# Gated attention scan: gate preparation in units of three chunks inside the chunk loop instead of in a stage ahead of it

## The edit

Three chunks form a unit; there are 8 units. The gates are loaded by unit into double buffers. Unit 0 is prepared ahead of the loop; unit w (1 to 7) is prepared during three chunks of the loop, spread over ScalarE, VectorE and TensorE between the chunk's own work. The log magnitude is now ln(re) + 0.5 ln(1 + tan^2) from the tangent that the angle needs anyway. The tables of ScalarE are changed twice in each unit. One PSUM bank, psP, serves the log sums, the angle sums and the transposed carries one after the other. The state's decays no longer come from matmuls: single rows of the log gates and of the decays are moved by DMA into a tile of three partitions, multiplied, and transposed. All loops over chunks are unrolled. GpSimd no longer takes part in the preparation. Of the diff, the removed lines of the TensorE and VectorE streams are left out, as they stand in the kernel above.

```diff
+    re_t = [sb(f"re{i}", [P, UC, DM]) for i in range(2)]
+    im_t = [sb(f"im{i}", [P, UC, DM]) for i in range(2)]
+    wk = sb("wk", [P, UC, DM])
+    vk = sb("vk", [P, UC, DM])
+    turns = sb("turns", [P, DM])
+    frac = [sb(f"frac{i}", [P, UC, DM]) for i in range(2)]
+    cos = [sb(f"cos{i}", [P, UC, DM]) for i in range(2)]
+    sin = [sb(f"sin{i}", [P, UC, DM]) for i in range(2)]
+    decay = [sb(f"decay{i}", [P, UC, 2, DM]) for i in range(2)]
...
-    psTh = [ps[:, b] for b in range(B)]
-    psG = [ps[:, B + b] for b in range(B)]
-    psL = ps[:, 0]
+    psP = ps[:, 0]
...
+            def load_decay(w):
+                par = w % 2
+                if w >= 2:
+                    sp.wait_ge(l_sum, UC * (w - 2) + UC)
+                    sp.wait_ge(gl_in, 16 * (w - 1))
+                sp.dma_start(re_t[par][:].rearrange("p u n -> p (u n)"), unit(a_re, w)).then_inc(re_in[par], 16)
+                if w >= 2:
+                    sp.wait_ge(th_sum, UC * (w - 2) + UC)
+                sp.dma_start(im_t[par][:].rearrange("p u n -> p (u n)"), unit(a_im, w)).then_inc(im_in[par], 16)
+
...
+            def logr_rows(w):
+
+                f = g_first(w)
+                sp.wait_ge(logr_ok, w + 1)
+                if w:
+                    sp.wait_ge(g_pre, w)
+                sp.dma_start(g_rows[0:UC - f, 2], re_t[w % 2][0:1, f:UC]).then_inc(gl_in, 16)
+
+            def decay_rows(w):
+
+                f = g_first(w)
+                sp.wait_ge(e_ok, UC * w + UC)
+                if not f:
+                    sp.dma_start(g_rows[0:1, 0], decay[1 - w % 2][P - 1:P, UC - 1, 0]).then_inc(ge_in, 16)
+                sp.dma_start(g_rows[1 - f:UC - f, 0], decay[w % 2][P - 1:P, 0:UC - 1, 0])\
+                  .then_inc(ge_in, 16)
+                sp.dma_start(g_rows[0:UC - f, 1], decay[w % 2][0:1, f:UC, 1])\
+                  .then_inc(ge_in, 16)
+
...
-            def norm(b):
-
-                act.wait_ge(mag2_high, b + 1)
-                act.activation(logr[:, batch(b)], logr[:, batch(b)], ACT.Ln).then_inc(ln_m, 1)
-                act.wait_ge(ln_m, b + 1)
-                act.activation(tmp[:, batch(b), 0:DM], logr[:, batch(b)], ACT.Exp, scale=-0.5).then_inc(inv_m, 1)
-                act.wait_ge(inv_m, b + 1)
-                act.activation(tmp[:, batch(b), 0:DM], tmp[:, batch(b), 0:DM], ACT.Ln, bias=1.0, scale=1e-6)\
-                   .then_inc(ln_norm, 1)
+            def log_re(w):
+                act.wait_ge(re_in[w % 2], 16 * (w // 2 + 1))
+                if w:
+                    act.wait_ge(logr_ok, w)
+                act.activation(wk[:], re_t[w % 2][:], ACT.Ln).then_inc(ln_re, 1)
+                act.wait_ge(ln_re, w + 1)
+                act.activation(vk[:], wk[:], ACT.Exp, scale=-1.0).then_inc(inv_re, 1)
+
+            def log_tan(w):
+                act.wait_ge(tan_ok, w + 1)
+                act.activation(vk[:], im_t[w % 2][:], ACT.Square).then_inc(tan_sq, 1)
+                act.wait_ge(tan_sq, w + 1)
+                act.activation(vk[:], vk[:], ACT.Ln, bias=1.0).then_inc(ln_sq, 1)
+
+            def log_norm(w):
+                act.wait_ge(ln_mag, w + 1)
+                act.activation(vk[:], wk[:], ACT.Exp, scale=-1.0).then_inc(inv_mag, 1)
+                act.wait_ge(inv_mag, w + 1)
+                act.activation(vk[:], vk[:], ACT.Ln, bias=1.0, scale=1e-6).then_inc(ln_norm, 1)
+
+            def decays(n):
+                w, r = n // UC, n % UC
+                act.wait_ge(l_sum, n + 1)
+                if w >= 2 and r == 0:
+                    act.wait_ge(qe_ok, UC * (w - 1))
+                    act.wait_ge(ke_ok, UC * (w - 1))
+                    act.wait_ge(ge_in, ge_count(w))
+                act.activation(decay[w % 2][:, r, 0], psP[:, 0:DM], ACT.Exp)
+                act.activation(decay[w % 2][:, r, 1], psP[:, 0:DM], ACT.Exp, scale=-1.0).then_inc(e_ok, 1)
+
+            def carry_exp(w):
+                act.wait_ge(gl_in, 16 * (w + 1))
+                row = g_rows[0:UC - g_first(w), 2]
+                act.activation(row, row, ACT.Exp).then_inc(g_exp, 1)
+
+            def angle(w):
+                act.activation(im_t[w % 2][:], im_t[w % 2][:], ACT.Arctan).then_inc(theta_ok, 1)
+
+            def rotation(w, part):
+                c, s, f = (t[w % 2][:, part] for t in (cos, sin, frac))
+                act.wait_ge(th_frac, UC * w + part.stop)
+                if w >= 2 and part.start == 0:
+                    act.wait_ge(q_rotated, UC * (w - 1))
+                    act.wait_ge(k_rotated, UC * (w - 1))
+                act.activation(c, f, ACT.Abs).then_inc(th_abs, 1)
+                act.wait_ge(th_abs, 2 * w + (1 if part.start == 0 else 2))
+                act.activation(c, c, ACT.Sin, bias=half_pi[:], scale=-TWO_PI).then_inc(cos_ok, 1)
+                act.activation(s, f, ACT.Sin, scale=TWO_PI).then_inc(trig_ok, 1)
+
...
+            log_re(0)
+            log_tan(0)
+            log_norm(0)
+            for n in range(UC):
+                decays(n)
+            carry_exp(0)
+            act.preload_act_table_set(TRIG)
+            act.wait_ge(cdone, 7)
+            angle(0)
+            rotation(0, slice(0, 1))
+            rotation(0, slice(1, UC))
             act.preload_act_table_set(LOG_EXP)
...
+            log_re(1)
+            for u in range(4):
+                evacuate(0, u)
+            log_tan(1)
+
+            for n in range(NT):
+                k, w = stage(n)
+                prep, more = w < NU, n + 1 < NT
+                if k == 0:
+                    if 1 < w <= NU:
+                        rotation(w - 1, slice(1, UC))
+                        act.preload_act_table_set(LOG_EXP)
+                    if prep:
+                        log_re(w)
+                if k == 1 and prep:
+                    log_norm(w)
+                if k == 2 and prep:
+                    decays(UC * w + 2)
+                    carry_exp(w)
+                    act.preload_act_table_set(TRIG)
+                    angle(w)
+                if more:
+                    evacuate(n + 1, 0)
+                    evacuate(n + 1, 1)
+                if k == 0 and prep:
+                    log_tan(w)
+                if k == 1 and prep:
+                    decays(UC * w)
+                if k == 2 and prep:
+                    rotation(w, slice(0, 1))
+                if more:
+                    evacuate(n + 1, 2)
+                    evacuate(n + 1, 3)
+                if k == 1 and prep:
+                    decays(UC * w + 1)
+                result(n)
...
-            def log_gate(b):
-
-                dve.wait_ge(ln_norm, b + 1)
-                dve.tensor_scalar(logr[:, batch(b)], logr[:, batch(b)], 0.5, LOG_CAP, ALU.mult, ALU.min)\
-                   .then_inc(capped, 1)
-
...
+            def tangent(w):
+                dve.wait_ge(inv_re, w + 1)
+                dve.wait_ge(im_in[w % 2], 16 * (w // 2 + 1))
+                dve.tensor_tensor(im_t[w % 2][:], im_t[w % 2][:], vk[:], ALU.mult).then_inc(tan_ok, 1)
+
+            def log_mag(w):
+                dve.wait_ge(ln_sq, w + 1)
+                dve.scalar_tensor_tensor(wk[:], vk[:], 0.5, wk[:], ALU.mult, ALU.add).then_inc(ln_mag, 1)
+
+            def lowest(w):
+                dve.wait_ge(re_in[w % 2], 16 * (w // 2 + 1))
+                dve.tensor_reduce(seen[:, 0, w:w + 1], re_t[w % 2][:], AX.XY, ALU.min).then_inc(low_ok, 1)
+
+            def highest(w):
+                dve.wait_ge(ln_mag, w + 1)
+                dve.tensor_reduce(seen[:, 1, w:w + 1], wk[:], AX.XY, ALU.max)
+
+            def log_ratio(w):
+                dve.wait_ge(ln_norm, w + 1)
+                dve.wait_ge(low_ok, w + 1)
+                dve.scalar_tensor_tensor(re_t[w % 2][:], wk[:], LOG_CAP, vk[:], ALU.min, ALU.subtract).then_inc(logr_ok, 1)
+
+            def wrap(n):
+                w, r = n // UC, n % UC
+                dve.wait_ge(th_sum, n + 1)
+                dve.tensor_scalar(turns[:], psP[:, 0:DM], MAGIC, MAGIC, ALU.add, ALU.subtract).then_inc(th_round, 1)
+                dve.wait_ge(th_round, n + 1)
+                dve.tensor_tensor(frac[w % 2][:, r], psP[:, 0:DM], turns[:], ALU.subtract).then_inc(th_frac, 1)
+
+            def carry(w):
+                rows = UC - g_first(w)
+                dve.wait_ge(ge_in, ge_count(w + 1))
+                if w:
+                    dve.wait_ge(g_tr, w)
+                dve.tensor_tensor(g_mid[0:rows], g_rows[0:rows, 0], g_rows[0:rows, 1], ALU.mult).then_inc(g_prod, 1)
+                dve.wait_ge(g_exp, w + 1)
+                dve.wait_ge(g_prod, w + 1)
+                for part in range(2):
+                    op = dve.tensor_tensor(g_both[0:rows, :, part], heads_of(g_mid[0:rows]), heads_of(g_rows[0:rows, 2]),
+                                           ALU.mult)
+                op.then_inc(g_pre, 1)
+
+            def carry_turned(w):
+                rows = UC - g_first(w)
+                dve.wait_ge(g_tr, w + 1)
```

(208 more changed lines are left out.)

316 lines of the change are left out of this document (67 added, 249 removed).

## The computation

```python
mag = np.sqrt(a_re * a_re + a_im * a_im)
scale = np.minimum(mag, 0.999) / (mag + 1e-06)
a_re_n, a_im_n = a_re * scale, a_im * scale
for t in range(S):
    S_re, S_im = (ar * S_re - ai * S_im + k_t v_t^T,  ar * S_im + ai * S_re)   # ar, ai: row t of a_re_n, a_im_n
    y[:, :, t] = q_t @ S_re
x = moe(y); return moe2(x)
```

## Baseline

| what | value |
| --- | --- |
| median of 3 runs | 1026.31 us (1026.31 to 1027.07) |
| profiled execution, its own time | 1026.63 us |
| span of the profiled execution | 1024.9 us |
| TensorE (PE) busy over the span | 896.1 us, 87% |
| VectorE (DVE) busy | 513.6 us, 50% |
| ScalarE (ACT) busy | 446.5 us, 44% |
| GpSimd (POOL) busy | 208.6 us, 20% |
| from 0 to 50 us: PE, DVE, ACT busy | 0.61, 41.30, 31.12 us |
| from 50 to 100 us: PE, DVE, ACT busy | 39.68, 35.45, 39.58 us |
| from 240 to 280 us (in the loop): PE, DVE, ACT busy | 40.00, 24.77, 15.21 us |

### One profiled run, no edit

How to read it: one execution, slowest core, us unless ns; L and a number is a source line. 1 busy time by engine, 2 the same in 40 slices (tenths; PEclk the granted TensorE clock), 3 DMA queues, 4 the chain that set the end, 5 groups by cost and what they waited for, 6 DMA issues and landing times. The chain is left out here.

```text
span 1024.9 us, 15439 instructions
## 1 busy us (share of the span) xinstructions
PE 896.1 (87%) x5646; PEld 802.0 (78%) x5647; DVE 513.6 (50%) x734; ACT 446.5 (44%) x656; POOL 208.6 (20%) x194
## 2 busy tenths in 40 slices
PE   0059699999999664799999949999999999999998
PEld 0015499999999323677878839999999999999998
DVE  6967555656564275111111105655555555555554
ACT  6696733434343440010110115565555555555554
POOL 8760234444442242122212200000000000000000
PEclk9999689999999885899999969999999999999999
DMA  9000112323230705144554120010101010100000
GB/s 382 32 0 0 32 48 70 115 69 115 69 116 17 293 8 238 32 154 167 212 219 163 38 62 16 9 39 8 40 9 39 9 39 9 39 8 24 1 24 24
DMA packets 23073, 76.52 MB, mean 75 GB/s; under 512 B 2706, under 2 KB 14996, under 8 KB 19700
## 3 DMA queue, kind: packets, MB, share of 16 engines
q1 hardware_dynamic: 20852, 69.23, 18.8%
q0 software_dynamic: 2176, 6.69, 2.1%
HBM read 63.32 MB, written 12.59 MB: 74 GB/s over the span
## 5 line engine op out<-in xcount | busy, mean ns | idle before, releaser
L1350 PE MATMUL ps_ffn<-x_hi,w_ffn_hi 128*128 128x384 f32 x384 | 129.3, 337 | 2.6 <-DVE tb L1324 1.4
L1350 PE MATMUL ps_ffn<-w_ffn_hi,g_hi 128*128 128x384 f32 x384 | 130.2, 339 | 1.4 <-DVE g_lo L1332 1.4
L1352 PE MATMUL ps_ffn<-x_hi,w_ffn_lo 128*128 128x384 f32 x384 | 128.9, 336 | 0.0
L1351 PE MATMUL ps_ffn<-x_lo,w_ffn_hi 128*128 128x384 f32 x384 | 128.9, 336 | 0.0
L1351 PE MATMUL ps_ffn<-w_ffn_lo,g_hi 128*128 128x384 f32 x384 | 128.4, 334 | 0.0
L1352 PE MATMUL ps_ffn<-w_ffn_hi,g_lo 128*128 128x384 f32 x384 | 128.3, 334 | 0.0
L1324 DVE SCALAR_TENSOR_TENSOR tb<-tb,ps_ffn 128x384 f32<-128x384 f32 x128 | 65.2, 551 | 112.3 <-ACT tb L1275 112.3
L1125 ACT ACTIVATE hid<-ps_moe 128x512 f32<-128x512 f32 x32 | 19.1, 597 | 185.9 <-PE ps_moe L1175 185.9
L1175 PEld LDWEIGHTS ps_moe<-xT,w_expert 128*128 128x128 f32 x768 | 90.8, 197 | 6.5 <-issue 2.5
L1271 ACT ACTIVATE tb<-tb 128x768 f32<-128x768 f32 x64 | 54.2, 847 | 90.0 <-DVE tb L1318 90.0
L1175 PE MATMUL ps_moe<-xT,w_expert 128*128 128x128 f32 x768 | 91.0, 280 | 2.1 <-issue 2.1
(11 more groups left out here) (186 smaller groups left out, 1642.4 us busy)
## 6 DMA issues: line engine op xcount, KB each, us to landing
w_expert<-w_in SPq DMA_DIRECT2D x16, 1536.0 KB, 9.8
qk<-qk_in SPq DMA_DIRECT2D x24, 384.0 KB, 3.3
cos<-a_re_in SPq DMA_DIRECT2D x4, 1152.0 KB, 12.2
sin<-a_im_in SPq DMA_DIRECT2D x4, 1152.0 KB, 14.5
v<-v_in SPq DMA_DIRECT2D x24, 192.0 KB, 3.1
x_all<-x_sb SPq DMA_DIRECT2D x4, 1152.0 KB, 5.5
xg<-x_all SPq DMA_DIRECT2D x24, 192.0 KB, 2.4
out<-ob SPq DMA_DIRECT2D x24, 192.0 KB, 1.9
```

Of the source, the lines that this page charges most:

```text
L1350: pe.matmul(out_ap, l_hi, r_hi, start=start, stop=False)
L1351: pe.matmul(out_ap, l_hi, r_lo, start=False, stop=False)
L1352: return pe.matmul(out_ap, l_lo, r_hi, start=False, stop=stop)
```

## On the chip

The edit cost 5.2% of the run time.

The changed kernel takes 1079.09 us (median of 4 runs, 1077.08 to 1081.46) against 1026.31 us before: 1.0525 times as long, 95% interval 1.0486 to 1.0563. It is 52.8 us slower, and 41 us slower than the likeliest case that was forecast.

A forecast was written before the change was run, and what follows sets the result against it. The prediction took TensorE to set the loop's pace: matmuls and waits add 4.8 us in each of 20 chunks, 96 us, against 84 us saved ahead of the loop, so +12 us: 1038 us, between 1004 and 1058.

The forecast's parts named there:

- the likeliest case: Whole kernel: 1038 us predicted, with a chance of 0.57 for slower and 0.37 for faster.
- The gain ahead of the loop: Stage ahead of the loop: most of it removed, so the first y comes near 55 us, 84 us earlier.
- The added matmuls: On TensorE's path in the loop: angle-sum matmuls and small carry transposes add about 6 us per unit.
- The three in-order waits of each unit: TensorE in the loop: carry transposes wait about 3.5 us, the log sum 2.4, the angle sum 2.3.
- The sum is 96 - 84: Whole kernel: 96 us added in the loop minus 84 us saved ahead of it gives +12 us.
- The range, 1004 to 1058 us: Whole kernel: the span given around the predicted 1038 us.
- The way to the other side: In the loop: waits hide behind queued matmuls, the loop gives back about 60 us, and the kernel ends near 1002 us.

## Review

### Why the prediction was wrong

**The main cause of the measured outcome.** Preparing the gates inside the loop makes the loop 130.4 us longer (325.5 instead of 195.1 us from the first y to the last), and the 79.3 us saved ahead of it do not pay for that. 29.9 us of the 130.4 are TensorE's added matmuls at full clock, at most 57.7 us its waits for ScalarE and VectorE, and at least 42.9 us are due to TensorE's granted clock, which falls from 1.00 to a mean of 0.83 over the loop, each time during a wait or shortly behind one. The last number was measured by filling the idle time: with about 200 useless matmuls put into the waits the clock stood at 1.00, and the kernel took 1034.8 us instead of 1079.1. With the same matmuls put just behind the waits the clock still fell, and it took 1106.4 us.

**The gain ahead of the loop, "84 us earlier" to the first y.** Right: 79.3 us earlier, at 59.7 us instead of the expected 55.

**The added matmuls, 6 us in each of 7 units.** Right in kind and too high: 42 us were expected and 29.9 us measured. With filler in the waits, at full clock, the records of angle sums and carry transposes are busy for 36.5 us in sum, and TensorE's total, without the filler, rose by 29.9. The difference is in records that overlap with others, and in two log sums that now lie ahead of the first y.

**The three in-order waits of each unit.** TensorE executes its stream in order and so stands behind ScalarE and VectorE at three places of each unit. The forecast named these places: the carry transposes 3.5 us, the log sum 2.4, the angle sum 2.3. Measured were 3.1, 2.0 and 2.3 us. With matmuls and waits together the forecast added 96 us to the loop (its own terms, 14.2 us for three chunks, give 95 over 20 chunks); at full clock it was 29.9 + 57.7 = 87.6 us. With filler in the waits, at full clock, the kernel came to 1034.8 us; the forecast for the change was 1038. That these two lie so close is in part luck: the loop came out 8.4 us lower than forecast and the gain ahead of it 4.7 us smaller.

**"The sum is 96 - 84".** This is the step that failed: the sum of added loop time and time saved ahead of the loop, +12 us. Every term was taken at the pace of a loop whose clock stood at 1.00, and there was no term for the clock; the runs showed at least 42.9 us in its place. In the kernel before, TensorE was busy 194.98 of the loop's 195.07 us; the change takes this away. The trace of before had the warning. In two stretches outside the loop, in which TensorE idles a third of the time and more, the clock stands at 0.70 and 0.69 (stretch, length, busy us of PE, PEld, DVE, ACT, POOL, granted clock, DMA share, GB/s):

```profile
100.00:130.00 30.00, 20.05 (x91) 14.03 (x91) 16.36 (x24) 21.32 (x26) 7.28 (x6) 0.70 0.10 27
360.00:400.00 40.00, 17.12 (x60) 6.88 (x59) 30.36 (x54) 11.19 (x12) 15.66 (x6) 0.69 0.38 157
```

A sum that puts waits into a loop bound by TensorE needs a second price beside the waits: the matmuls behind them at half pace. Around one of the changed kernel's waits the clock was 0.91 in the idle 2.3 us and 0.50 in the 5.7 us behind it. The trace shows 14 such falls at 19 waits. The Trainium skill's page "TensorE: Matmul & The Clock Gate" describes, in the section "HAM oscillation — how this bites in real kernels", a loop with waits for DMA whose matmuls run at half rate again after each wait. The trace here agrees in part, with a mean clock of 0.83 over the loop: its waits are for other engines and mostly shorter than those of the page's loop, and only 14 of the 19 go with a fall.

**The range, 1004 to 1058 us.** No term behind it was a slower engine, and the measured 1079.1 us lie 21 us above it. The direction, slower with a chance of 0.57, was right.

**The way to the other side, waits hidden behind queued matmuls, 1002 us.** The change as it stands does not hide them, but part of the way can be gone: with all three waits moved behind ready work the kernel took 1042.1 us, and with filler at the waits that were left 1013.6 us, 0.9916 times the kernel before (0.9879 to 0.9952). How far it would go with those waits removed instead of filled was not tried.

### What to carry to other kernels

Before work is spread into a loop that TensorE bounds, list the places at which TensorE will stand behind another engine, and price each one twice: the wait, and the queued matmuls behind it at 1.2 GHz until the clock is granted again. The second price is a risk and not a fixed cost: here 14 of 19 waits went with a fall. Read the granted clock of each stretch beside its busy time: with the carry transposes moved and two of three waits filled, a chunk was busy all of its 14.92 us at a clock of 0.64, which is more than its work takes at full clock. Removing one wait of several may bring little more than its own length; here the loop's mean clock came to 1.00 only with all three places filled, and stayed at 0.84 when all three were moved and short waits were left.

### What was not expected of the hardware

- Adding work made the kernel faster: about 200 useless matmuls (390 records in the loop, 47.3 us busy) in TensorE's waits took 44.3 us off the time.
- A short wait can be dear. With all three waits moved, one of 1.51 us was followed by about 12 us at a granted clock of 0.50, in which TensorE was busy without a break. The Trainium skill, "TensorE: Matmul & The Clock Gate", section "A second HAM failure mode: psum-queue depth-cycling", tells of a kernel whose short idle times between groups of matmuls are frequent enough to make the clock swing between its two levels. This loop agrees in that its waits, none over 1.51 us, went with a mean clock of 0.84.
- The clock can also fall with TensorE busy. With filler at the waits that were left, it stood at 1.00 over 6 us that were all busy and then at a mean of 0.51 over the next 10 us, all busy too. The wait is then not the whole story; what else counts is open.
- Executions of the same kernel spread with the clock: with the carry transposes alone moved, four runs took 1047.2 to 1062.7 us, at mean clocks of 0.931 to 0.911. With filler at all three waits they spread over 2.8 us.
